# Shares taken four units at a time, second products by fourths of columns, and output by row groups in a fused attention and mixture kernel

### What is the reference?

```python
def _attn_ref(q, k, v):                       # (4, 8, 1152, 64) each
    q_pool = q.reshape(B, H, S // 2, 2, D).mean(axis=3)
    scores = D ** -0.5 * np.matmul(q_pool, k.transpose(0, 1, 3, 2))
    scores = scores - np.max(scores, axis=-1, keepdims=True)
    attn = np.exp(scores)
    attn = attn / (np.sum(attn, axis=-1, keepdims=True) + 1e-09)
    return np.matmul(attn, v)

x = attn_out.transpose(0, 2, 1, 3).reshape(2304, 512)

def _moe_ref(x, w_gate, w1, w2):              # 8 experts, 512 -> 1024 -> 512
    P = np.exp(x @ w_gate - (x @ w_gate).max())
    for _ in range(8):
        P /= P.sum(1, keepdims=True) + 1e-09
        P /= P.sum(0, keepdims=True) + 1e-09
        P *= N / E
    return sum(P[:, e:e + 1] * (np.maximum(x @ w1[e], 0.0) @ w2[e]) for e in range(8))

def _moe2_ref(x, phi, w1, w2):                # 32 slots, four for each of 8 experts
    logits = x @ phi
    d = softmax(logits, axis=0); c = softmax(logits, axis=1)
    slot_input = d.T @ x
    slot_out[4e : 4e + 4] = np.maximum(slot_input[4e : 4e + 4] @ w1[e], 0.0) @ w2[e]
    return c @ slot_out                       # (2304, 512)
```

### Which lines change?

- **Start.** q of pair 0 is loaded first and added by DVE instead of POOL; k of pair 0 comes in three thirds with their own semaphores, and each third is turned and split by itself. Natural tiles go by thirds of k. Two w2 units are loaded right behind, and six quads of them are turned among the natural tiles into `pv` and `misc`, which ACT copies into eight new places of `wring`. q of pair 1 is turned after the first scores. v comes with one DMA for both heads.
- **Turning w2** begins at quad 6, with other places for the small steps.
- **Shares by four units.** `parts(b, quad)` takes four units with sixteen matmuls; `h_t` holds five units, `G_AT` is 5, 9, 17, 25. The room comes from x: one `x_split` buffer, split tile by tile right after the last unit's tile has been made.
- **Tail.** `PLACES` loses one x buffer and gains a part of `h_t`; three loads instead of five stand among the last w1 loads; five spare units.
- **Second products** go by fourths of the columns: sixteen matmuls of 32 partitions by 128 columns for each MB, so that group `c` ends with columns 128c to 128c + 127 of the whole sum.
- **Output.** Two tiles at a time, for each tile four matmuls with 32 rows and 128 columns, one for each row group and each into its own bank; ACT and DVE copy two banks each; 512 KB a store.

```diff
+    EARLY_ORDER = [CHUNKS * t + c for c in range(CHUNKS) for t in range(FIRST_TILES)]
+    W2_BEHIND = {2: [0], 4: [1], 6: [2], 8: [3, 4, 5]}
+    EARLY = [("turn", 0, i) for i in range(FIRST_PIECES)] \
+        + [x for i, n in enumerate(EARLY_ORDER) for x in [("nat", 0, n)] + [("w2", 0, m) for m in W2_BEHIND.get(i, [])]] + [("turn", 1, 0)]
...
+            load_q(0)
+            for c in range(CHUNKS):
+                load_first_k(c)
+            early_w2(sp)
+            load_k(1)
+            load_q(1)
             load_v(0)
...
+            dve.wait_ge(q_in[0], 32)
+            dve.tensor_tensor(q_sum[0][:, :, :, :].rearrange("p j a d -> p a j d"), q_raw[0][:, :, :, 0:D], q_raw[0][:, :, :, D:2 * D], ALU.add).then_inc(pooled, 1)
...
-    TURNED = 3
-    G_AT = [5, 9, 13, 17]
+    TURNED = COLS + 1
+    G_AT = [5, 9, 17, 25]
...
-            MAX_AT, TOP_AT, ROUND_AT = 5, 8, [12 + 6 * i for i in range(ROUNDS)]
-            for i in range(3, STEPS):
+            MAX_AT, TOP_AT, ROUND_AT = 11, 14, [20 + 5 * i for i in range(ROUNDS)]
+            for i in range(FIRST + 3, STEPS):
...
-            def parts(b, pair):
+            def parts(b, quad):
...
-                for u in (2 * pair, 2 * pair + 1):
+                for u in units:
                     for j in range(FB):
...
-                    if pu % 2 == 1 and pi == BLOCKS[pb] - 1:
-                        parts(pb, pu // 2)
+                    if pu % COLS == COLS - 1 and pi == BLOCKS[pb] - 1:
+                        parts(pb, pu // COLS)
...
+                if b >= 1:
+                    act.wait_ge(h_made, N0[b] - BLOCKS[b - 1] + i + 1)
+                for batch, s, rows, o in tokens_of((T0[b] + i) * P, P):
+                    last = act.activation(x_hi[:, :, i * P + o:i * P + o + rows], xraw[:, batch * DK:(batch + 1) * DK, s:s + rows], ACT.Copy)
                 last.then_inc(x_high, 1)
...
                 keep(n)
+                if u == UNITS - 1 and b + 1 < NB:
+                    split_x(b + 1, i)
...
-            EARLY_AT = [PIECES * UNITS * (NB - 1) + n for n in (6, 10, 14, 18, 26)]
+            EARLY_AT = [PIECES * UNITS * (NB - 1) + n for n in (6, 10, 14)]
...
                 for j in range(FB):
-                    last = pe.matmul(g_ps[j * SLOTS:(j + 1) * SLOTS, :], h2[:, e * HB + n * FB + j, :], weights[:, j, :],
-                                     start=(e == 0 and n == 0), stop=(e == E - 1 and n == 1))
+                    for c in range(COLS):
+                        last = pe.matmul(g_ps[c * SLOTS:(c + 1) * SLOTS, 0:P], h2[:, e * HB + n * FB + j, :], weights[:, j, c * P:(c + 1) * P],
+                                         start=(e == 0 and n == 0 and j == 0), stop=(e == E - 1 and n == 1 and j == FB - 1))
...
-            for t in range(TT):
-                if t >= 4:
-                    pe.wait_ge(o_kept[t % 2], (t - 4) // 2 + 1)
-                pe.matmul(O_PS[t % 4][:, :], c_t[:, t, :], slots4, start=True, stop=True).then_inc(o_made, 1)
+            for r in range(OUTPUTS):
...
+                for t in range(AT_ONCE):
+                    for c in range(COLS):
+                        rows = slice(c * SLOTS, (c + 1) * SLOTS)
+                        last = pe.matmul(O_PS[r % 2][c][:, t * P:(t + 1) * P], c_t[rows, AT_ONCE * r + t, :], slot_out[rows, :], start=True, stop=True)
+                last.then_inc(o_made, 1)
```

More of the change, by code:

```diff
@@ L147, in attention @@
         q_in = [sem(f"q_in{i}") for i in range(2)]
+        first_k_in = [sem(f"first_k_in{i}") for i in range(CHUNKS)]
         consts = sem("consts")
@@ L799, in _ @@
                 load_w1(p)
-            for u in range(EARLY_UNITS, UNITS):
+            for u in range(EARLY_UNITS + EARLY_QUADS // DK, UNITS):
                 load_w2(u)
@@ L943, in hidden @@
                     for m, (a, w) in enumerate(((x_hi, hi), (x_hi, lo), (x_lo, hi))):
[L944 removed]
+                        last = pe.matmul(h_ps[n % 3][:, :], a[:, k, toks], w[:, k, :], start=(k == 0 and m == 0), stop=(k == DK - 1 and m == 2))
                 last.then_inc(h_made, 1)
@@ L955, in turn @@
                 last.then_inc(t_made, 1)
-            def parts(b, pair):
+            def parts(b, quad):
                 m = BLOCKS[b] * P
-                pe.wait_ge(t_kept, unit_tiles(b, 2 * pair + 1))
-                if pair == 0 and b >= 1:
+                units = range(COLS * quad, COLS * (quad + 1))
+                pe.wait_ge(t_kept, unit_tiles(b, units[-1]))
+                if quad == 0 and b >= 1:
                     pe.wait_ge(z_kept, b)
-                for u in (2 * pair, 2 * pair + 1):
+                for u in units:
                     for j in range(FB):
```

248 lines of the change are left out of this document (149 added, 99 removed).

### Where does the old version spend its time?

How to read it: one execution, slowest core, us unless ns; L and a number is a source line. 1 busy time by engine, 2 the same in 40 slices (tenths; PEclk the granted TensorE clock), 3 DMA queues, 4 the chain that set the end, 5 groups by cost and what they waited for, 6 DMA issues and landing times.

```text
span 1835.7 us, 30979 instructions
## 1 busy us (share of the span) xinstructions
PE 1788.5 (97%) x12845; PEld 1293.0 (70%) x12845; DVE 1014.1 (55%) x1280; ACT 780.7 (43%) x1145; POOL 427.5 (23%) x319
## 2 busy tenths in 40 slices
PE   6999999999999999999999999999999999999887
PEld 5777677777766677777777777777777777777342
DVE  5667677776655455555555555555555555554211
ACT  2444444444446544444444444444444444444101
POOL 3677778777770000000000000000000000000000
PEclk9999999999999999999999999999999999999876
DMA  9513122131006444444444444444444434555997
GB/s 289 135 40 78 40 64 54 40 79 40 16 13 207 171 150 148 130 141 146 137 140 140 134 150 137 138 147 130 149 138 133 154 127 142 180 183 181 366 387 280
DMA packets 179291, 259.57 MB, mean 141 GB/s; under 512 B 47056, under 2 KB 65488, under 8 KB 178384
## 3 DMA queue, kind: packets, MB, share of 16 engines
q1 hardware_dynamic: 179152, 257.59, 44.2%
HBM read 252.84 MB, written 11.01 MB: 144 GB/s over the span
## 4 chain that ended last, share of the span: by engine, by line
PE 63%; DMA 2%; ACT 1%; SPq 1%; DVE 1%; issue 0%
PE ring L944 43%; PE ring L954 7%; PE ring L965 4%; PE pv L1000 3%; DMA wring<-in_moe_w_dram 2%; PE ring L856 1%; SPq L830 1%; PE ring L1110 1%; PE ring L867 1%; PE ring L1051 1%; DMA xraw<-in_moe_w_dram 1%; PE ring L1000 1%; DVE w_lo L1232 0%; ACT w_hi L1127 0%; PE ring L1074 0%; ACT hring L1134 0%
## 5 line engine op out<-in xcount | busy, mean ns | idle before, releaser
L944 PE MATMUL ring<-w_hi,x_split 128*128 128x512 f32 x2304 | 791.5, 405 | 2.2 <-DVE w_lo L1232 2.2
L944 PEld LDWEIGHTS ring<-w_hi,x_split 128*128 128x128 f32 x2304 | 432.7, 188 | 125.6 <-issue 36.2
L944 PE MATMUL ring<-w_lo,x_split 128*128 128x512 f32 x1152 | 449.8, 390 | 0.0
L1232 DVE TENSOR_TENSOR w_lo<-w_raw,w_hi 128x1024 fp32r<-128x1024 f32 x288 | 352.5, 1224 | 149.5 <-ACT w_hi L1127 149.5
L1274 DVE COPY h_t<-ring 128x512 f32<-128x512 f32 x288 | 199.1, 691 | 276.9 <-PE ring L954 276.9
L502 POOL TENSOR_TENSOR acc<-acc,pt 128x576 f32<-128x576 f32 x217 | 307.3, 1416 | 74.2 <-ACT pt L378 60.9
L1127 ACT ACTIVATE w_hi<-w_raw 128x1024 fp32r<-128x1024 f32 x288 | 302.5, 1050 | 0.0
L439 DVE TENSOR_REDUCE neg_part<-ring 116x2 f32<-116x768 f32 (+1 forms) x240 | 223.1, 947 | 104.9 <-PE ring L277 100.6
L378 ACT ACTIVATE pt<-ring 128x576 f32<-128x576 f32 x288 | 182.0, 651 | 225.8 <-PE ring L294 225.8
L1171 ACT ACTIVATE wring<-ring,pw 128x512 f32<-128x512 f32 x160 | 110.2, 689 | 323.4 <-PE ring L944 323.4
L944 PEld LDWEIGHTS ring<-w_lo,x_split 128*128 128x128 f32 x1152 | 217.4, 189 | 37.8
(11 more groups left out here) (190 smaller groups left out, 1827.9 us busy)
## 6 DMA issues: line engine op xcount, KB each, us to landing
w_raw<-in_moe_w_dram SPq DMA_DIRECT2D x288, 512.0 KB, 3.3
wring<-in_moe_w_dram SPq DMA_DIRECT2D x31, 1024.0 KB, 9.8
xraw<-in_moe_w_dram SPq DMA_DIRECT2D x12, 1024.0 KB, 14.3
hring<-in_moe_w_dram SPq DMA_DIRECT2D x12, 1024.0 KB, 14.5
q_raw<-in_q_dram SPq DMA_DIRECT2D x32, 288.0 KB, 5.3
k_raw<-in_k_dram SPq DMA_DIRECT2D x32, 288.0 KB, 6.6
v_raw<-in_v_dram SPq DMA_DIRECT2D x32, 288.0 KB, 3.2
spare<-in_moe_w_dram SPq DMA_DIRECT2D x6, 1024.0 KB, 16.3
```

The lines of the kernel that those rows point to most:

```text
L944: last = pe.matmul(h_ps[n % 3][:, :], a[b % 2][:, k, toks], w[:, k, :], start=(k == 0 and m == 0), stop=(k == DK - 1 and m == 2))
L1232: dve.tensor_tensor(w1_lo[v % 2][:, 2 * c:2 * c + 2, :], w1_raw[:, 2 * (p % RAWS):2 * (p % RAWS) + 2, :], w1_hi[v % 2][:, 2 * c:2 * c + 2, ...
```

### How fast was the old version?

| | us |
|---|---|
| median of 3 runs | 1835.84 (1832.44 to 1836.49) |
| profiled execution: its own time | 1837.53 |
| profiled execution: span from first to last instruction | 1835.7 |
| attention's first scores matmul (L291) starts | 27.95 |
| turning w2 starts / the main loop's first matmul | 565.2 / 621.47 |
| last tile's shares in the tail (L965) start | 1700.18 |
| output's first matmul (L1110) starts | 1815.33 |
| mean granted TensorE clock | 0.979 |

### Did it help?

The kernel now needs 0.79% less time.

The changed kernel took 1819.36 us (median of 4 runs, 1817.87 to 1820.6) against 1834.14 us for the kernel before on the same chip: a ratio of 0.9921, 95% interval 0.9905 to 0.9938, 14.8 us less. 1815.3 us was forecast, with a range of 1809 to 1825. The profiled execution took 1820.6 us, its span is 1818.8 us.

A forecast was written before the change was run, and what follows sets the result against it. TensorE, busy for 97% of the span, was taken as the bound, with DMA binding the tail; -9.0 + 1 - 4.2 - 4 + 0 + 0 - 4.3 = -20.5 us from the 1835.84 us median gave 1815.3 us, range 1809 to 1825.

The forecast's parts named there:

- rival 1: Output: operand loads into different row groups don't overlap, so it takes about 1 us more than before; 1820.6 us, chance 0.32.
- shares, 28 visits fewer: Main loop: TensorE switches to narrow matmuls and back 43 times instead of 71, at 0.32 us each: -9.0 us.
- one x buffer, eight seams: Between blocks: splitting x ahead of w1 on ScalarE costs some 0.1 us a seam, 0.2 across batches: +1 us.
- turning w2: six quads: Turning w2: six of 64 quads are done before, each 0.50 us of ScalarE copies: -3.0 us.
- turning w2: small steps: Turning w2: changed order covers the chain of maximum, exponential and row sums before the first column sum: -1.2 us.
- start: Before the first scores: q summed on VectorE, k by thirds; first scores at about 23, not 27.95: -4 us.
- tail's loads: Tail: the same 48 MB are loaded, with the queue full from 1708 on before and after: 0 (-2 to +2).
- second products: Tail: sixteen matmuls of 128 columns stream as many columns as four of 512, and TensorE waits for DMA anyway: 0.
- output: Output: four row groups side by side take 0.22 us a tile, then stores bind; end at 1831.4 against 1835.7: -4.3 us.
- That is 0.05 us more than the spare: Seam between blocks: x's split delays w1's by about 0.52 us against 0.47 to spare; some 0.1 us a seam.
- Rival 3: Seams: splitting x on one buffer delays the tile by 1 us or more at each of eight; about 1825 us, chance 0.10.
- 12.2 + 2.1: Output, after the first store: 4.7 MB stored at 387 GB/s in 12.2 us, plus 2.1 us for a store's landing.

The follow-up runs named there:

- pairs: The changed kernel with its shares taken two units at a time again: 1827.26 us, ratio 0.9962 to the kernel before.
- w1_early: The changed kernel with the second piece of the next block's first w1 split a tile earlier: 1816.54 us, ratio 0.99 to the kernel before.
- quads0: The changed kernel with no quad of w2 turned early among the natural tiles: 1822.78 us, ratio 0.9939 to the kernel before.
- out_old: The changed kernel with the second products and output of the kernel before: 1822.76 us, ratio 0.9933 to the kernel before.
- apart: The changed kernel with three products of a block moved away from the shares, to tiles 11, 19, 27: 1826.5 us, ratio 0.9952 to the kernel before.

### Why was the prediction right, and where it was off?

The sign, the range and the largest term were right; the time was 4.1 us too low. It came nearer to rival 1's 1820.6 us than to the forecast, so the time alone would have spoken for the rival; the output's records rule it out. Term by term, from the stages and the runs:

| term | forecast | measured | by |
|---|---|---|---|
| shares, 28 visits fewer | -9.0 | -9.3; -7.9 to -8.7 | `pairs`: main loop less the moved half call; whole kernel |
| one x buffer, eight seams | +1 | +3.2 | seams; `w1_early` takes them away |
| turning w2: six quads | -3.0 | -3.9 to -4.4 | `quads0` |
| turning w2: small steps | -1.2 | +0.6 | `quads0` against before |
| start | -4 | -4.2, +0.2 back | stage; first steps of attention |
| tail's loads | 0 | -0.3 to +0.3 | stage, less the larger share call |
| second products | 0 | 0 | `out_old`, same tail |
| output | -4.3 | -2.9 to -3.3 | stage; `out_old` |

- **Shares.** Right, and for the reason given. 28 visits at 0.325 us (`apart`) are 9.1 us; `pairs`, with all 71 visits, has a main loop 10.1 us longer, 0.85 of it a half call that stands in the tail otherwise, so 9.3; the whole kernel is 7.9 to 8.7 us slower than the changed kernel's two medians. The last call in the tail now has four units and not two, +0.85 us there and as much less in the loop, nothing in sum, as forecast; the stage of the tail shows it (+1.15 us, +0.55 run again).
- **One x buffer.** This term was mis-sized, 3.2 us instead of 1 (within its bounds of 0 to 4). The step that failed was "That is 0.05 us more than the spare": it moved VectorE's start by ScalarE's delay alone and left its duration at 1.22 us. The duration became 1.47, 0.24 of a seam's 0.36 us, since GpSimd's subtraction, which formerly ran half a block away, now stands in that very place. Rival 3 had the cause in brackets ("GpSimd's subtraction slower beside VectorE") but priced it at 1 us a seam; it is 0.36, and it is VectorE that waits.
- **Turning w2.** Right in size by two errors that cancel. The six quads are worth 3.9 us where both executions have the half-clock stretch in the stage, and 4.4 against the one that has not, not 3.0. The step that failed was "so the chain is covered: -1.2 us": the wait for the chain is gone, but the stage is paced by ScalarE's copies, as the prediction itself says at its head, and TensorE waits for these instead. With 64 quads as before the new places took 0.6 us more.
- **Start.** Right in size. First natural tile at 10.44 (forecast 10.1), first scores at 23.71 (23). Of the 1 us to be given back behind them only 0.2 shows, with before at half clock in its first 5 us there, so its true size stays open; the two misses nearly cancel. The cover I named ("the six quads of w2 lie beside them") isn't whole: the maxima take 0.5 us longer with them, and the way from the first natural tile to the columns was 9.44 us in `quads0` and 9.86 to 11.02 in the changed kernel and its likes, later the later the clock rose. At equal clock the quads cost 0.6 us; what they cost when it rises late was not run without them.
- **Output.** Rival 1 was wrong: the row groups run side by side, 0.22 us a tile. The first store was forecast 2.1 us behind the first matmul and came 2.14 behind. The step that failed was the one after it, "12.2 + 2.1": from the first store to the end are 15.35 us and not 14.3, and the clock isn't the reason: 15.3 to 15.8 at full clock too. From the issue to the first packet pass 0.90 us, from there to the last packet 13.70, and 0.77 to the end of the span. The middle microseconds move 360 to 397 GB/s, the last two only 313 and 33, so the 4.7 MB take 13.7 us and not 12.2. Why the stores thin out at their end stays open.
- **What was added up.** The terms corrected by the runs are -9.3 + 3.2 - 3.8 - 4.2 + 0.3 - 2.9 = -16.7 us, and the profiled spans differ by 16.9. The forecast was -20.5, taken from the median of three runs, 1835.84 us; a fourth run put that median at 1834.14. So 5.7 us fewer came than forecast (14.8 between the medians), and 1.7 of them do not show in the 4.1 us by which the time was missed: that is luck. The 2 us between spans and medians come from this, that the profiled execution of before lay high; what in it was slow was not tested.

### What carries over to other kernels?

Where an engine switches between narrow and full-width matmuls, count the switches: here each cost 0.32 us, whatever stood in it, and regrouping the same work was worth 9 us. When a change frees memory by moving work next to other work, price the neighbours too: two subtractions on VectorE and GpSimd, each harmless alone, took away a third of that gain, and splitting w1 a tile earlier gave it back. An engine with gaps isn't free cover if its clock is low in just that stretch: the first early quad took 0.66 us at full clock and 1.11 at half. And removing a wait gains nothing in a stage that another engine paces: 1.19 us of one wait went, 1.5 us of another came.

### What was not expected of the hardware?

- VectorE and GpSimd exclude each other for whole instructions even where one is tiny: beside GpSimd's sum 0.17 us became 1.67 (a subtraction of 128x6), and copies of 128x6 took 0.72, 1.28, 1.68 and 1.78. Each of the five ended 0.03 us after the sum.
- Four row groups with operands of 128 columns run side by side: 0.11 us a record and group at full clock, where 128-row records of four columns followed each other at 0.115. The price of an operand's columns is paid once for four groups.
- Between 10 and 16 us into the kernel matmuls of 384 columns are 0.32 us apart and then 0.17. The profile prints a granted clock of 1.00 for both, since the trace's first clock record, at full clock, starts only at the change (13.29 us in the changed kernel, 19.51 before). A granted clock of 1.00 ahead of the first record says nothing: go by the matmuls' spacing. The moment differs by up to 2.7 us between executions, counted from the first natural tile, and moved the maxima's columns by 1.2 us.
